# Looping more of TensorE's attention rounds, with x copied to one of two places

### What is the reference?

```python
# attention: batch 4, 8 heads, seq 768, head_dim 64
for c in range(seq // 32):
    q_c = q[:, :, 32*c : 32*c+32]
    keys = concat(mem_k, k[:, :, max(0, 32*c-16) : min(768, 32*c+40)])    # up to 64
    a = softmax(q_c @ keys.T / 8)
    out[:, :, 32*c : 32*c+32] = a @ concat(mem_v, v[same window])
x = out as (3072 tokens, 512)
# mixture: 8 experts, 4 slots each
logits = x @ phi
slot_input = softmax(logits, over tokens).T @ x
slot_out[e] = relu(slot_input[e] @ w1[e]) @ w2[e]       # 512 -> 1024 -> 512
x = softmax(logits, over slots) @ slot_out
# last layer
h = x @ w_in                                            # 512 -> 1024
s = h * softmax(h); ln = (s - mean) / sqrt(var + 1e-6) * g_ln
return ln @ w_out
```

### Which lines change?

TensorE's loop now runs seven passes, rounds 3 to 16; rounds 0 to 2 and 17 to 19 stay straight code. VectorE, after it has written x of group g to its one of eight places, copies it to `x_now[g % 2]`, and TensorE transposes from there, so the place depends only on whether the round is odd, and the four branches go. What the waits of the loop checked of `xT_out`, `d_out`, `l_out` and `slot_out` is dropped in it; VectorE's copy waits for the transposes of the group two before. Where a piece of work isn't in every pass (logits, their transposes, slots, the scores of round 16) a branch, in part a nested one, chooses it. So that the last passes can wait for the same counts as the others, GpSimd writes four small memsets and VectorE one. The wait for `fixed` moves from before round 0 to round 1.

```diff
--- before.py
+++ after.py
@@ -71,12 +71,12 @@
             return ctx.enter_context(nc.semaphore(name))
 
 
-        (fixed, ones, cst, small, nmx, bs, nm12, negtop, f, fbs, tot, foldt, tsum, rinv, acc,
+        (fixed, ones, cst, small, nmx, bs, nm12, sa_pad, negtop, f, fbs, tot, foldt, tsum, rinv, acc,
          nmax, rsum, negmax, esum, usum, negmean, ssq, scale, st, sT, L), RING = layout(top[0], [
             ("fixed", [P, 3 * P + FC2 + NQ], F32), ("ones", [P, P], F32), ("cst", [P, 4], F32),
             ("small", [P, 2 * NT], F32),
             ("nmx", [P, B], F32), ("bs", [P, B], F32), ("nm12", [P, NQ, B], F32),
-            ("negtop", [P, 1], F32), ("f", [P, B], F32), ("fbs", [P, B], F32), ("tot", [P, 1], F32),
+            ("sa_pad", [P, 4], F32), ("negtop", [P, 1], F32), ("f", [P, B], F32), ("fbs", [P, B], F32), ("tot", [P, 1], F32),
             ("foldt", [P, NS], F32), ("tsum", [P, NS], F32), ("rinv", [P, NS], F32),
             ("acc", [P, B, DM], F32),
             ("nmax", [P, 2, T], F32), ("rsum", [P, 2, 2, T], F32), ("negmax", [P, 2, 1], F32),
@@ -89,12 +89,12 @@
         RS = 6
         (ring,), A = layout(RING, [("ring", [P, RS, DC * F1], F32)])
 
-        (qk, kW, vW, Z, PT, x, xT, LT, edT, ed), _ = layout(A, [
+        (qk, kW, vW, Z, PT, x, xT, LT, edT, ed, x_now), _ = layout(A, [
             ("qk", [P, 2, S + KW], F32), ("kW", [P, 2, NC, KEYS], F32),
             ("vW", [P, 2, NC, D + 1], F32), ("Z", [P, 2, T, 2, KEYS], F32), ("PT", [P, T, P], F32),
             ("x", [P, 2 * HP, T, P], F32), ("xT", [P, DC, S], F32),
             ("LT", [P, TQ * P], F32), ("edT", [P, TQ * P], F32),
-            ("ed", [P, TQ, QR], F32)])
+            ("ed", [P, TQ, QR], F32), ("x_now", [P, 2, T, P], F32)])
 
         SLOT = 4 * DC * F1
         slots = [ring[:, n, :] for n in range(RS)]
@@ -130,7 +130,7 @@
         scored, maxed, shifted, exped = sem("scored"), sem("maxed"), sem("shifted"), sem("exped")
         p_turned, p_out = sem("p_turned"), sem("p_out")
         pv_done, summed, inverted, x_done = sem("pv_done"), sem("summed"), sem("inverted"), sem("x_done")
-        x_turned, xT_out = sem("x_turned"), sem("xT_out")
+        x_copied, x_turned, xT_out = sem("x_copied"), sem("x_turned"), sem("xT_out")
 
         lt_mm, lt_out, lt_max, d_exp = sem("lt_mm"), sem("lt_out"), sem("lt_max"), sem("d_exp")
         d_turned, d_out, l_turned, l_out = sem("d_turned"), sem("d_out"), sem("l_turned"), sem("l_out")
@@ -293,6 +293,10 @@
                 pool.tensor_copy(kW[:, g % 2, :, 0:NM],
                                  qk[:, g % 2, S + KW - NM:S + KW].unsqueeze(1).to_broadcast([P, NC, NM]))\
                     .then_inc(kw_set, 1)
+
+            pool.wait_ge(kw_set, 2 * G)
+            for n in range(4):
+                pool.memset(sa_pad[:, n:n + 1], 0.0).then_inc(kw_set, 1)
 
             def stage(i, p):
                 pool.tensor_copy(ctile[:, p, :], cT[:, bass.ds(i * P, P)]).then_inc(ct_staged, 1)
@@ -485,6 +489,12 @@
                     dve.tensor_tensor(x[:, g % (2 * HP)].rearrange("q t (h d) -> q h t d", h=2),
                                       o[:, :, :, 0:D], rsum[:, 1].unsqueeze(3).to_broadcast([P, 2, T, D]), ALU.mult)\
                         .then_inc(x_done, 1)
+                    dve.wait_ge(x_done, g + 1)
+                    wait(dve, x_turned, g - 1)
+                    dve.tensor_copy(x_now[:, g % 2], x[:, g % (2 * HP)]).then_inc(x_copied, 1)
+                if it == G:
+                    dve.wait_ge(p_turned, G - 1)
+                    dve.memset(small[:, 0:1], 0.0).then_inc(shifted, 1)
 
             dve.wait_ge(lt_max, B)
             dve.wait_ge(fixed_in, 16)
@@ -627,17 +637,17 @@
                                          skip_group_check=True)
                 last.then_inc(lt_mm, 1)
 
-            def turn_x(slot):
+            def turn_x(p):
 
                 for t in range(T):
-                    last = pe.transpose(psum[:, 6 + t // 4, t % 4 * P:(t % 4 + 1) * P], x[:, slot, t, :], ident)
+                    last = pe.transpose(psum[:, 6 + t // 4, t % 4 * P:(t % 4 + 1) * P], x_now[:, p, t, :], ident)
                 last.then_inc(x_turned, 1)
 
             def wait_pv(g, p, loads):
 
                 pe.wait_ge(p_out, g + 1)
                 pe.wait_ge(v_in[p], loads)
-                wait(pe, x_done, g)
+                wait(pe, x_copied, g)
 
             def pv(p):
 
@@ -693,6 +703,8 @@
                         pe.wait_ge(kw_set, it * 2 + 2)
                         wait(pe, shifted, it)
                     scores(it % 2)
+                if it == 1:
+                    pe.wait_ge(fixed_in, 16)
                 b = batch_at(it, 4)
                 if b is not None:
                     logits(b + 1, min(it - 1, G))
@@ -704,9 +716,9 @@
                     b = batch_at(it, 6)
                     if b is not None:
                         pe.wait_ge(slot_out, b + 1)
-                    pe.wait_ge(x_done, it - 2)
+                    pe.wait_ge(x_copied, it - 2)
                     wait(pe, xT_out, it - 3)
-                    turn_x((it - 3) % (2 * HP))
+                    turn_x((it - 3) % 2)
                 if 0 <= it - 2 < G:
                     wait_pv(it - 2, it % 2, 16 * ((it - 2) // 2 + 1))
                     pv(it % 2)
@@ -720,37 +732,33 @@
                 if 0 <= it - 1 < G:
                     turn_p(it - 1, (it - 1) % 2, it + 1 < G)
 
-            pe.wait_ge(fixed_in, 16)
-            for it in range(5):
+            for it in range(3):
                 plain_round(it)
-            with pe.Fori(1, 6) as k:
+            with pe.Fori(0, 7) as k:
                 for odd in range(2):
                     it = k * 2 + (3 + odd)
-                    scores(1 - odd)
+                    if odd == 0:
+                        scores(1)
+                        with pe.If(k % 2 == 0):
+                            with pe.If(k >= 1):
+                                logits(k // 2, it - 1)
+                    else:
+                        with pe.If(k < 6):
+                            scores(0)
+                    wait_pv(it - 2, 1 - odd, k * 16 + (16 + 16 * odd))
+                    turn_x(odd)
+                    pv(1 - odd)
                     with pe.If(k % 2 == 0):
                         if odd == 0:
-                            logits(k // 2, it - 1)
+                            with pe.If(k >= 1):
+                                turn_logits(k // 2, it - 2)
                         else:
-                            pe.wait_ge(d_out, k // 2)
-                            pe.wait_ge(l_out, k // 2)
-                    if odd == 0:
-                        with pe.If(k >= 3):
-                            pe.wait_ge(slot_out, (k - 1) // 2)
-                    pe.wait_ge(xT_out, it - 3)
-                    wait_pv(it - 2, 1 - odd, k * 16 + (16 + 16 * odd))
-                    for slot in range(HP):
-                        with pe.If(k % HP == slot):
-                            turn_x(2 * slot + odd)
-                    pv(1 - odd)
-                    if odd == 0:
-                        with pe.If(k % 2 == 0):
-                            turn_logits(k // 2, it - 2)
-                    else:
-                        for b in range(2):
-                            with pe.If(k == 2 * b + 2):
-                                slots_of(b * HP, it - 2)
+                            with pe.If(k % 4 == 2):
+                                slots_of(0, it - 2)
+                            with pe.If(k == 4):
+                                slots_of(HP, it - 2)
                     turn_p(it - 1, odd, True)
-            for it in range(15, G + 4):
+            for it in range(17, G + 4):
                 plain_round(it)
             pe.wait_ge(max_spread, 1)
             pe.wait_ge(x_done, G)
```

### What did one profiled run look like?

One profiled execution on the slowest core, in us unless ns is written; L12 is line 12 of the kernel. 1 busy time (PEld: TensorE's weight loads), 2 busy tenths in 40 slices (PEclk: granted clock), 3 DMA queues, 4 the chain that ended last, 5 costly groups with the idle time before them and its releaser, 6 DMA issues.

```text
span 365.2 us, 11161 instructions
## 1 busy us (share of the span) xinstructions
PE 311.7 (85%) x4610; PEld 225.9 (62%) x4610; DVE 179.8 (49%) x291; ACT 158.5 (43%) x269; POOL 92.7 (25%) x220
## 2 busy tenths in 40 slices
PE   1476767869787678999987999999999999999995
PEld 1364555557575432342233788888888888888884
DVE  0445334555553228400146757667567567567440
ACT  1213231535354331140068466565565565665641
POOL 4131111122320000000039823324224224224230
PEclk9998578999998988999989999999999999999999
DMA  8969776999996998999940000100100100100101
GB/s 313 368 237 356 281 292 217 332 387 390 416 342 218 338 404 291 397 429 424 400 166 0 30 30 30 57 29 29 57 29 29 57 29 29 57 29 31 55 31 58
DMA packets 14617, 70.23 MB, mean 192 GB/s; under 512 B 1536, under 2 KB 1664, under 8 KB 12928
## 3 DMA queue, kind: packets, MB, share of 16 engines
q1 hardware_dynamic: 14592, 69.87, 50.1%
HBM read 63.58 MB, written 6.29 MB: 191 GB/s over the span
## 4 chain that ended last, share of the span: by engine, by line
PE 74%; issue 10%; DMA 6%; ACT 4%; DVE 3%; SPq 1%; POOL 0%; POOLq 0%; DVEq 0%; ACTq 0%
PE psum L870 35%; PE psum L886 6%; PE psum L614 6%; PE psum L648 5%; DMA w_in_sb<-in_w_in_dram 5%; PE psum L789 4%; PE psum L685 4%; PE psum L633 3%; PE psum L857 3%; PE psum L625 2%; DMA fixed<-in_fixed_dram 2%; PE psum L672 2%; PE psum L826 1%; PE psum L846 1%; DVE u_sb L601 1%
## 5 line engine op out<-in xcount | busy, mean ns | idle before, releaser
L870 PE MATMUL psum<-Wh,utH 128*128 128x512 f32 x192 | 77.0, 401 | 0.3 <-DVE utL L576 0.3
L870 PE MATMUL psum<-Wl,utH 128*128 128x512 f32 x192 | 75.0, 391 | 0.0
L870 PE MATMUL psum<-Wh,utL 128*128 128x512 f32 x192 | 74.8, 390 | 0.0
L576 DVE TENSOR_TENSOR utL<-psum,utH 128x512 fp32r<-128x512 f32 x48 | 33.1, 691 | 54.2 <-ACT utH L441 54.2
L432 ACT ACTIVATE e_sb<-psum,negmax 128x1024 f32<-128x1024 f32 x24 | 26.8, 1115 | 36.7 <-DVE negmax L585 32.8
L292 POOL COPY kW<-qk 128x1344 f32<-128x1344 f32 x16 | 20.9, 1308 | 80.5 <-DMA qk<-in_qk_dram 80.5
L870 PEld LDWEIGHTS psum<-Wl,utH 128*128 128x128 f32 x192 | 36.0, 188 | 7.7
L870 PEld LDWEIGHTS psum<-Wh,utH 128*128 128x128 f32 x192 | 36.1, 188 | 7.3 <-DVE utL L576 0.7
L870 PEld LDWEIGHTS psum<-Wh,utL 128*128 128x128 f32 x192 | 36.2, 188 | 6.7
L614 PE MATMUL psum<-kW,qk 64*32 64x64 f32 x1536 | 22.8, 260 | 14.9 <-DMA fixed<-in_fixed_dram 7.8
L463 DVE TENSOR_REDUCE nmax<-psum 128x12 f32<-128x768 f32 x16 | 15.3, 958 | 36.8 <-PE psum L614 36.8
(11 more groups left out here) (112 smaller groups left out, 438.6 us busy)
## 6 DMA issues: line engine op xcount, KB each, us to landing
qk<-in_qk_dram SPq DMA_DIRECT2D x16, 784.0 KB, 7.0
vW<-in_v_dram SPq DMA_DIRECT2D x16, 780.0 KB, 6.0
ring<-in_w_dram SPq DMA_DIRECT2D x24, 512.0 KB, 7.1
slot<-in_w_dram SPq DMA_DIRECT2D x6, 2048.0 KB, 11.4
ring<-in_w_dram SPq DMA_DIRECT2D x3, 2048.0 KB, 12.3
out_dram<-o_sb SPq DMA_DIRECT2D x24, 256.0 KB, 2.0
slot<-in_w_dram SPq DMA_DIRECT2D x2, 1024.0 KB, 11.6
w_in_sb<-in_w_in_dram SPq DMA_DIRECT2D x2, 1024.0 KB, 16.0
```

Of the source, the lines that this page charges most:

```text
L576: dve.tensor_tensor(utL[:, pp, cs, :].rearrange("p c t -> p (c t)"), psum[:, 4 + half, :], utH[:, pp, cs, :].bitcast(F32).rearrange("p c t ...
L870: last = pe.matmul(psum[:, 6 + p, :], a[:, p, c, :], w[:, c, :], start=(c == 0 and a is utH and w is Wh), stop=(c == FC2 - 1 and w is Wl))
```

### How fast was the old version?

| what | value |
|---|---|
| time, median of 3 runs | 370.18 us (369.74 to 373.37) |
| the profiled execution: time, span | 367.02 us, 365.2 us |
| TensorE busy (matmul) | 311.7 us, 85% of the span |
| VectorE, ScalarE, GpSimd busy | 179.8, 158.5, 92.7 us |
| mean granted TensorE clock | 0.952 of full |
| granted clock 20 to 40, 40 to 60, 60 to 80 us | 0.83, 0.67, 0.99 |
| DMA in 20 to 40, 40 to 60, 80 to 100 us | 286, 265, 402 GB/s |
| DMA busy share in the same stretches | 0.82, 0.74, 1.01 |
| VectorE copy 128x768 f32, out of SBUF (line 541) | 556 ns |
| first scores (line 614) wait for the load of `fixed` | 7.8 us, one wait |
| x multiplied by the inverse sums on VectorE (line 485) | 16 times 958 ns |

### Faster or slower?

The kernel now needs 3.2% less time.

The changed kernel takes 358.6 us (median, 357.05 to 361.39) against 370.0 us (369.74 to 373.37) for the kernel before: a ratio of 0.968, with a 95% interval of 0.959 to 0.977. The prediction was 361.4 us, between 356 and 368. The profiled execution took 357.36 us, with a span of 355.6 us and a mean granted clock of 0.973; before it was 365.2 us at 0.952.

The account below looks back on a forecast made before the run. TensorE's own instruction sequence, nearly DMA, was taken to bound attention, whose end sets the kernel's end. Head 4 + first scores 1 + loop branches 3 + tail 1.5 - copies 0.7 = 8.8 us gained: 361.4 us, between 356 and 368.

Parts of the forecast that it names:

- attention's rounds were held by TensorE's own sequence: Up to about 110 us: TensorE's own instruction sequence sets the attention rounds, and where that runs well, nearly DMA.
- cold rounds turned warm would pay: Rounds five and six, 18.7 us as the loop's first pass, become a later pass; later rounds take 6.0 us each.
- the head: Rounds three to six: the loop's first pass moves to three and four; worth up to 6 us, counted as 4.
- the tail: Round fifteen's 2.58 us pause becomes a warm pass, but code behind the loop stays cold: 1.5 us gained.
- the branches: Loop rounds: dropping the branches that chose x saves perhaps 0.7 us a round, 7 us over ten; 3 counted for DMA.
- part of it is the half clock, which may stay: Rounds five and six: part of their excess time is TensorE's half clock, so 4 us counted of up to 6.
- The first scores without the wait for the load of `fixed`: Start of attention: the first scores no longer wait for `fixed`, 1 us gained.
- The copies at the end: Last rounds: VectorE's copies of x, about 0.56 us each, lie on the path there; about 0.7 us lost.
- The end of attention does set the end of the kernel: After attention: its end releases the last weight loads, so a microsecond gained there reaches the kernel's end almost whole.
- The strongest case on the other side: 14 rounds: copies and nested branches delay VectorE's maximum 0.7 us each, cold pauses only move; 373 us; slower had chance 0.05.

### Why was the prediction right, and where its terms were not?

The kernel became 11.4 us faster (370.0 to 358.6 us, ratio 0.968, 0.959 to 0.977), and 8.8 us were forecast. That attention's rounds were held by TensorE's own sequence, and that cold rounds turned warm would pay, was right. That the sum came so close is in part luck, as its terms missed in both directions: in the traces the head gave 3.3 us more than forecast and the tail 1.2 us more, while rounds eight to fourteen, where most of the 3 us for the branches were to come from, lost 1.6 in the changed kernel's trace.

**Main cause: two rounds of attention no longer run on code that TensorE runs for the first time.** With the loop starting at round three instead of five, rounds five and six became a later (warm) pass of it and fell from 18.7 to 10.0 us, while rounds three and four still ran new (cold) code (15.5 us before, 16.8 after). With everything else of the change but the loop over its old rounds, the kernel took 369.7 us against 370.9 (ratio 0.995, 0.991 to 0.999): it differs from the changed kernel in the loop's range alone, and nearly all of the gain is gone. With the longer loop, but with the four branches put back and no copy, the kernel took 356.4 us (ratio 0.964, 0.958 to 0.970), no less a gain than that of the whole change. Ending the loop at round fourteen as before, so that only the head changed, gave 359.5 us, as much as the whole change. That the pauses are fetches of instructions is an inference: the transfers on the instruction queue fell from 19 to 12 (15 in a kernel with eight straight rounds, 18 and 19 in kernels with ten, as before), and the pauses stand in code at its first run, in straight code 254 instructions apart (127 matmuls with their weight loads lie between the pause from 29.71 us and the one from 35.88 us). The Trainium skill, "Runtime: NRT & Kernel Launch", section Instruction fetch mechanics, says that instructions come in blocks of 16 KiB, 256 of them; this trace agrees with 0.31 MB in 19 packets and with the spacing. The page of the Trainium skill calls the cost of a block's boundary "mostly hidden" and says that kernels prefer full unrolling where possible. Here pauses of up to 3.1 us stand in code at its first run, at that spacing where it is straight, and looping two more rounds at each end was faster by 3%, so the measurement decides against it for this kernel.

**The head, forecast 4 us, gave 7.3 us** from the scores of round three (24.76 to 24.11) to those of round seven (58.91 to 50.95). The step that failed in size is "part of it is the half clock, which may stay". Of the 8.7 us that rounds five and six became shorter, 5.1 were idle time of TensorE (7.0 us before, 1.9 after) and the other 3.6 busy time for the same matmuls (11.70 us before, 8.14 after), in line with the granted clock of 0.68 and 1.00 in these two rounds. From 40 to 60 us TensorE was granted 1.00 instead of 0.67, that is, its level of 2.4 GHz all through, where it had been at 1.2 GHz for part of it, and six transposes took 0.87 us instead of 1.53. That the shorter pauses kept the clock up is read from these stretches; no run changed the clock alone.

**The first scores without the wait for the load of `fixed`, forecast 1 us, gave at most 0.65.** They started at 7.13 us instead of 7.77, but round two waits for kW, the key windows that GpSimd lays out, from the third load of qk, and its scores started only 0.2 us earlier (15.65 against 15.84).

**The branches, forecast 3 us, gave nothing that the runs can show.** This is the term of the prediction that failed: 0.7 us a round for the branches that chose x, 7 us in all, of which 3 were counted because of what DMA needs. The old body does cost time: with the pieces of w1, which the rounds load for the expert stage, loaded after attention's own loads, so that DMA has room, rounds eight to fourteen took 6.16 us each with it and 5.16 us with the new one. Of this 1.0 us the four branches are about half; the rest went with the waits and the two further branches that the change drops. That split is an estimate from the pauses before the transposes of x, 7.3 us over the seven rounds with the old body, 4.2 with the four branches alone put back, 0.8 with neither. But with all loads a round needs 784 KB of qk, 780 of v and on average 768 of w1, which is 2.39 MB, as these KB are 1,024 bytes (the prediction counted 2.3 MB); at the 412 GB/s that DMA reached when it was never idle a round takes 5.8 us, and at the prediction's own 402 GB/s 5.9, while the rounds before took 6.0. So some 0.2 us a round was to be had, 2 us over ten rounds. It was had with the four branches and without them: the long loop with the branches took 5.74 us a round, and the kernel with the new body and rounds fifteen and sixteen straight 5.8. The medians agree (356.4 us with the branches and without the copies, 358.6 us without and with them, with overlapping runs): it is not shown that dropping the four branches helped, nor that it hurt.

In the changed kernel's own trace the rounds took 6.2 us. TensorE ran ahead of qk and waited 2.26 us for it before 74 us; the granted clock was lower after that, and the next logits took 3.64 instead of 1.93 us. DMA then ran at 379 GB/s on average instead of 412; each load of qk and v waits for TensorE to free its buffer. The wait is not enough to explain the clock: in the kernel with rounds fifteen and sixteen straight, whose rounds eight to fourteen are the same code, TensorE waited 2.52 us at that place and did the logits in 1.93 us. Why the clock fell in the one execution and not in the other stays open.

**The tail, forecast 1.5 us, is not resolved.** From the scores of round fifteen to the last product with v the time fell from 18.4 to 15.7 us in the traces, but a kernel with rounds fifteen and sixteen straight took 359.5 us, with overlapping interval, and showed no long pause there. The longest pause of the tail stood in round fifteen before (2.58 us), in round sixteen with the new body and the old range (2.90 us), and was 1.44 us, in round seventeen, with the longer head alone.

**The copies at the end, forecast 0.7 us lost**, are there: TensorE waits 2.11 us for VectorE before the last transposes of x where it waited 1.58, so 0.5 us.

**The end of attention does set the end of the kernel**, as forecast: the last wait is for the last weights (17.08 us for w_in before, 19.40 us for w_out after), and a lead of 10.0 us at the first expert product became 9.6 us at the end.

The strongest case on the other side, 373 us because the copies of x would hold VectorE up in every round, did not come: with room on DMA the rounds with copies took 5.16 us, less than the 6.0 us of the rounds without them before.

### What carries over to other kernels?

Before you price a loop's branches or an unrolled copy, find where TensorE's pauses without a releaser stand: if they come only when code is first run and are gone in the second pass, starting the loop earlier was worth more here than a leaner body, and the clock, 0.67 of full in the stretch with the pauses and 1.00 without, was part of the prize. Then work out what DMA needs for a round; a saving below that floor turned pauses without a releaser into waits for data here. To learn the price of a cost hidden behind DMA, move a load that is not needed yet out of the stretch and compare the rounds, with kernels that differ in that cost alone: here the old body had waits beside its branches, and the 1.0 us a round is the price of both.

### What did the runs show of the hardware that was not expected?

**Pauses in first-run code depend on what else DMA carries.** With the w1 pieces loaded late, the pause in the product with v of round three was 0.34 us instead of 3.03 us in the same place. Not every pause shrank: in the kernel before, the pause in round four's scores fell from 2.76 to 0.29 us with the pieces late, but the next one grew from 1.63 to 2.72. All pauses without a releaser of rounds two to four of the changed kernel came to 10.1 us, and to 6.1 with the pieces late.

**A VectorE copy beside GpSimd.** The copies of x, 128x768 f32, take 561 ns at the median and up to 1.67 us. The one at 83.81 us in the changed kernel ran while GpSimd laid out kW. VectorE:

```profile
82.82 0.96 DVE L489 TENSOR_TENSOR x<-psum,rsum 128x768 f32<-128x768 f32 x1
83.81 1.55 DVE L494 COPY x_now<-x 128x768 f32<-128x768 f32 x1
```

GpSimd:

```profile
83.64 1.31 POOL L292 COPY kW<-qk 128x1344 f32<-128x1344 f32 x1 [4.75 <-DMA qk<-in_qk_dram]
84.89 0.67 POOL L293 COPY kW<-qk 128x192 f32<-128x192 f32 x1
```

It ended 0.41 us after the end of GpSimd's first copy (84.95 us), and TensorE waited 0.75 us for it. The other copies of x agree: of the sixteen the six that met a GpSimd copy took 0.64 to 1.67 us and ended 0.40 to 0.42 us after that copy did, and the other ten took 0.56 us. Where a second GpSimd copy, the small one, followed, it took 0.67 us, five times, against 0.35 us at most elsewhere. A reduction that reads PSUM did not mind: the one at 42.15 us kept its 0.96 us though GpSimd copied from 41.49 to 43.09 us. The Trainium skill, "SBUF — State Buffer", section Terms, says that VectorE and GpSimd share a port pair held for a full instruction, so that the loser blocks. All of these overlaps agree with it, but no run set it apart.
